# Router logits: transposes that keep two parts apart, replaced by products with a 32x16 matrix

**Trace summary.** The page is one execution under the profiler, slowest core; times in us unless marked ns, Lnnn a source line. Parts: engine busy times, 40 slices in busy tenths (PEclk is TensorE's granted clock), DMA queues, the critical chain, the costliest instruction groups (busy, mean ns, idle before and its releaser), DMA issues.

```text
span 935.9 us, 16792 instructions
## 1 busy us (share of the span) xinstructions
PE 913.9 (98%) x5593; PEld 803.3 (86%) x5594; DVE 462.0 (49%) x756; ACT 326.5 (35%) x765; POOL 288.6 (31%) x310
## 2 busy tenths in 40 slices
PE   9999995999999999999999999999999999999998
PEld 6888872888888888888799999999999999999997
DVE  5888868855517477573064332333333333333223
ACT  5666671444444444444332122112122112121111
POOL 2333353368668588865200000100010011001000
PEclk9999996999999999999999999999999999999999
DMA  7777773656346266354040000100010001000000
GB/s 170 181 182 178 223 263 95 232 181 213 122 148 224 79 224 214 123 164 161 23 136 1 23 23 1 46 12 11 23 34 11 22 25 42 0 0 23 12 1 34
DMA packets 94070, 90.77 MB, mean 97 GB/s; under 512 B 65712, under 2 KB 66160, under 8 KB 94032
## 3 DMA queue, kind: packets, MB, share of 16 engines
q1 hardware_dynamic: 82480, 63.75, 22.9%
q0 software_dynamic: 7808, 19.96, 6.5%
q10 hardware_dynamic: 3744, 6.58, 1.9%
HBM read 74.24 MB, written 16.02 MB: 96 GB/s over the span
## 4 chain that ended last, share of the span: by engine, by line
PE 96%; DVE 2%; ACT 1%; issue 0%; ACTq 0%; DVEq 0%
PE ps L1620 32%; PE ps L1638 16%; PE ps L1519 15%; PE ps L1538 15%; PE ps L1380 4%; PE ps L1358 3%; PE ps L1368 2%; PE ps L1550 2%; PE ps L1334 2%; PE ps L1492 1%; PE ps L1348 1%; PE ps L1436 1%; PE ps L1424 1%; PE ps L1322 1%; PE ps L1597 1%
## 5 line engine op out<-in xcount | busy, mean ns | idle before, releaser
L1620 PE MATMUL ps<-n_t,arena 128*128 (+1 forms) x1728 | 312.8, 335 | 0.0
L1620 PEld LDWEIGHTS ps<-n_t,arena 128*128 128x128 f32 x1728 | 303.4, 188 | 6.1
L1638 PE MATMUL ps<-arena,u_split 128*128 128x512 f32 x648 | 162.8, 395 | 0.9 <-DVE u_split L1257 0.9
L1519 PE MATMUL ps<-arena,x_t 128*128 x600 | 144.5, 397 | 1.0 <-ACT x_t L824 1.0
L1538 PE MATMUL ps<-arena,h_t 128*128 x600 | 143.3, 394 | 1.1 <-DVE h_t L1288 1.1
L1638 PEld LDWEIGHTS ps<-arena,u_split 128*128 128x128 f32 x648 | 119.5, 188 | 23.5 <-ACT u_split L927 1.3
L1519 PEld LDWEIGHTS ps<-arena,x_t 128*128 128x128 f32 x600 | 112.1, 190 | 23.9 <-issue 1.6
L1538 PEld LDWEIGHTS ps<-arena,h_t 128*128 128x128 f32 x600 | 111.0, 188 | 24.1 <-issue 1.5
L1250 DVE TENSOR_TENSOR act_u<-act_u,ps 128x384 f32<-128x384 f32 x72 | 39.8, 552 | 178.1 <-ACT act_u L916 178.1
L1050 DVE TENSOR_TENSOR arena<-stage,arena 128x2048 fp32r<-128x2048 f32 x39 | 117.8, 3020 | 1.3
L1047 DVE CAST arena<-stage 128x2048 fp32r<-128x2048 f32 x39 | 56.4, 1445 | 100.8 <-PE ps L1538 99.3
(11 more groups left out here) (191 smaller groups left out, 901.9 us busy)
## 6 DMA issues: line engine op xcount, KB each, us to landing
stage<-in_moe_w_dram SPq DMA_DIRECT2D x30, 1024.0 KB, 5.2
y_slots<-y_out ACTq DMA_DIRECT2D x25, 256.5 KB, 2.7
x_g<-x_rows SPq DMA_DIRECT2D x18, 256.0 KB, 5.1
v_local<-in_v_dram SPq DMA_DIRECT2D x24, 128.0 KB, 2.8
stage<-in_moe_w_gate_dram SPq DMA_DIRECT2D x3, 1024.0 KB, 5.1
stage<-in_moe_w_val_dram SPq DMA_DIRECT2D x3, 1024.0 KB, 5.0
stage<-in_moe_w_out_dram SPq DMA_DIRECT2D x3, 1024.0 KB, 5.3
qk_in<-in_q_dram SPq DMA_DIRECT2D x24, 96.0 KB
```

Source lines behind the costliest of these rows:

```text
L1519: last = mm_(ps[:, f, :], x_t[:, pa, cc, :], arena[:, bass.ds(off + col, 512)], start=cc == 0 and n == 0, stop=cc == KD - 1 and n == 2)
L1620: last = mm_(ps[:, 2 * n + j % 2, 0:MT], arena[:, col:col + P], rows, start=cc == 0 and i == 0, stop=cc == KD - 1 and i == 2)
L1638: last = mm_(ps[:, 4 + t, :], u_split[:, j % 2, pa, t * P:(t + 1) * P], arena[:, at + pb * CH:at + pb * CH + 512], start=j == 0 and i == 0 ...
```

**Timings so far.**

| | before |
|---|---|
| median of three runs | 937.23 us |
| the profiled execution, its own time | 937.52 us |
| its span in the trace | 935.9 us |
| TensorE matmul busy | 913.9 us (98%) |
| VectorE busy | 462.0 us (49%) |
| ScalarE busy | 326.5 us (35%) |
| GpSimd busy | 288.6 us (31%) |
| TensorE's share of the chain that ended last | 96% |
| VectorE's share of that chain | 2% |

**Reference program.**

```python
# x: 2304 x 512, output of the attention; w_gate and w_output_gate: 512 x 8
logits = x @ w_gate
e_idx = np.argmax(logits, axis=1)
logits_s = logits - logits.max(-1, keepdims=True)
probs = np.exp(logits_s)
probs /= probs.sum(-1, keepdims=True) + 1e-09
gate_w = probs[np.arange(N), e_idx]
eom = 1.0 / (1.0 + np.exp(-(x @ w_output_gate)))
for e in range(E):
    mask = e_idx == e
    h = np.maximum(x[mask] @ w1[e], 0.0)
    ye = h @ w2[e]
    out[mask] = gate_w[mask, None] * eom[mask, e, None] * ye
```

**Modification.** A constant 32x16 matrix `pick` is made on VectorE near the end of the attention, as the sum of two blocks of the identity: it has a one at (i, i) and at (16 + i, i). The transposes of `lg_t` become plain products of each tile of `lg_t` with `pick`, so that 16 columns for each tile reach PSUM, already the sum of the high and the low part. The tile `lg` in SBUF goes, and so do the copy and the addition that filled it; the maximum, the difference and the later product read the sums from PSUM.

```diff
+        pick = c("pick", [4 * E, 2 * E])
...
-        lg = w("lg", [P, NT, 2 * E])
...
+                    dve.wait_ge(cst, 1)
+                    dve.tensor_tensor(pick[:, :], ident[0:4 * E, 0:2 * E], ident[0:4 * E, 2 * E:4 * E],
+                                      ALU.add).then_inc(pick_ready, 1)
...
-                both = ps[:, 6 + half, 0:n * 4 * E].rearrange("p (t a e) -> p t a e", t=n, a=2)
-                link(dve.tensor_copy(lg[:, now, :], both[:, :, 1, :]))
-                link(dve.tensor_tensor(lg[:, now, :], both[:, :, 0, :], lg[:, now, :], ALU.add))
-                link(dve.tensor_reduce(r_max[:, now], lg[:, now, 0:E], AX.X, ALU.max))
-                dve.tensor_tensor(r_rel[:, now, :], lg[:, now, 0:E], wide(r_max[:, now]), ALU.subtract)\
+                lg = ps[:, 6 + half, 0:n * 2 * E].rearrange("p (t e) -> p t e", t=n)
+                link(dve.tensor_reduce(r_max[:, now], lg[:, :, 0:E], AX.X, ALU.max))
+                dve.tensor_tensor(r_rel[:, now, :], lg[:, :, 0:E], wide(r_max[:, now]), ALU.subtract)\
                    .then_inc(rel_ready, 1)
...
-                link(dve.tensor_tensor(r_g[:, now, :], r_hot16[:, at + 1:at + n + 1, :], lg[:, now, E:2 * E], ALU.mult))
+                link(dve.tensor_tensor(r_g[:, now, :], r_hot16[:, at + 1:at + n + 1, :], lg[:, :, E:2 * E], ALU.mult))
...
-                    last = nc.tensor.transpose(ps[:, 6 + bank, at * 4 * E:(at + 1) * 4 * E],
-                                               lg_t[:, t * P:(t + 1) * P], ident[0:4 * E, 0:4 * E])
+                    last = mm_(ps[:, 6 + bank, at * 2 * E:(at + 1) * 2 * E], lg_t[:, t * P:(t + 1) * P], pick[:, :],
+                               start=True, stop=True)
...
             pe.wait_ge(gates_ready, 2)
+            pe.wait_ge(pick_ready, 1)
```

More of the change, by code:

```diff
@@ L285, in build @@
         gates_ready = sem("gates_ready")
+        pick_ready = sem("pick_ready")
         xg_tr_ready = sem("xg_tr_ready")
```

**Predicted.** TensorE was taken to bound the whole span, but to wait for a VectorE chain between the last logits and the first expert. From 937.23 us, -0.68 + 0.05 = -0.63 us gave 936.6 us, range 935.2 to 938.1.

**Effect.** The kernel needs nearly the same time, 0.28% more.

The changed kernel took 939.6 us in the median of 22 runs (936.24 to 942.11); the kernel before took 937.63 us (22 runs, 935.58 to 939.62). The medians are 1.97 us apart. The ratio on record, which is not the quotient of the medians, is 1.0028, with a 95% interval from 1.0019 to 1.0036: slower by about 2.6 us (1.8 to 3.4).

The account below looks back on a forecast made before the run.

Parts of the forecast that it names:

- the change acts on a chain of dependent operations behind the logits: Between the last logits and the first expert, TensorE waits for dependent VectorE operations; the change acts there, -0.63 us in sum.
- So products with 16 columns should cost no more than the transposes did.: On TensorE, the 18 products replacing transposes add nothing: transposes 0.12 us apiece, fp32 products with 65 columns 0.09 us.
- 0.68 us removed.: On VectorE's chain, the second half's copy (0.32 us), addition (0.32 us) and 0.02 us of issue behind each go.
- Reading PSUM.: The maximum, difference and product on VectorE now read PSUM, adding at most 0.05 us for all three.
- Making `pick`.: One short VectorE operation in the attention makes it, beside TensorE's path; no term in the sum.
- Everything moves forward together.: Behind the second half, ranks, slots, gather and first expert move forward; part is lost if the gather lands no earlier.
- The way to a slower end.: Work before the experts meets weight loads or a lower clock differently; first experts over 2 us late, about 939.5 us; 0.07.

**Why the prediction was wrong.**

**The main cause.** The changed kernel is slower because a plain fp32 product is two TensorE instructions where a transpose is one, and each of those two is dearer too. The 18 products were 36 instructions, busy for 4.9 us; the 18 transposes were busy for 2.2 us. With products in place of the transposes and VectorE's copy and addition left in, the stretch from the first logits product to the second half's maximum grew from 17.26 to 19.63 us (+2.37), and the kernel took 941.35 us beside 937.65. The trace of the changed kernel adds it up: four groups of three took 0.77 us each instead of 0.30 (+1.88). Behind the last logits product there stood ScalarE's copy of the last group and its three transposes, 0.94 us, and now the twelve instructions of the last two groups, 1.45 us (+0.51). With VectorE's 0.68 us taken off, 1.7 us are left, and the changed kernel's two traces show 1.59 and 1.58 (the last group's eight logits instructions were 0.09 us shorter).

The second instruction weighs more than the price of one. With transposes kept and VectorE's copy and addition gone the stretch was 16.61 us. With fp32r products, one instruction each, it was 17.11 us (+0.50) and the kernel took 937.3 us. With fp32 products, two instructions each, it was 18.85 us (+1.74 more). One instruction stood for 0.14 us on the chain in fp32r and 0.13 us in fp32, a transpose for 0.10 us.

**What of it lies on the path.** That the change acts on a chain of dependent operations behind the logits was right, but only for VectorE. The groups of turned logits stand between transposes of x and products with the gates on a TensorE that was busy for 15.96 us of the 16 us from 127 to 143 us. There every group is on the path, not only the last. The prediction weighed the saving by its place and the cost not at all, since it took that to be zero.

**"So products with 16 columns should cost no more than the transposes did."** This step failed. It divided the 22.1 us of the attention's fp32 products by the 256 of the row, and got 0.09 us apiece. The 256 are instructions, not products: the code issues four for each unit of the attention, and the chain of waits shows them as eight (0.70 to 0.72 us in the last units). A product thus cost twice that, 0.17 us, and a transpose 0.12 us. The count could be seen in the profile before: 448 such instructions up to 160 us (256 with 72 columns of weights, 192 with 96) for 56 units of four products. So the term of the sum that was put at nothing was the 18 products, and it measured +2.37 us.

The second half of the step, that 16 columns must be cheaper than 65, failed as well. An instruction of the products with `pick` stood for 0.13 us on the chain, one of the attention's with 65 columns for 0.06 to 0.09 us. The number of columns that stream by did not matter: with 32 columns instead of 16, six instructions took 0.78 us instead of 0.77. What was larger is the other operand, the weights: 128 columns of `lg_t` here, 72 or 96 there. This line of the profile before is of the products with 96:

```profile
L1380 PE MATMUL ps<-v_local,probs_t 128*96 128x65 f32 x192 | 19.8, 245 | 0.0
```

By busy time an instruction took 0.09 us with 72 columns of weights (22.1 us for 256), 0.10 us with 96 (19.8 us for 192) and 0.14 us with 128 (4.9 us for 36). A weight load took 186 ns on average with 128 columns against 148 with 72. Transposes of the same 128 columns loaded in 136 ns. That the weight load sets the pace fits these rows, but no run varied it alone, and the products differ in their rows too (32 here, 128 there). The Trainium skill, "FP8 and Floating Point Precision", section "TensorE Precision Notes", says that true fp32 takes four passes through the array; the traces show two instructions a product, and whether each holds two passes no run here shows.

**"0.68 us removed."** Right. With the copy and the addition taken out and the transposes kept, the stretch fell by 0.65 us. The first half's copy and addition were off the path, as foreseen: they ran from 141.58 to 142.23 us before, while TensorE was busy with the last group's logits products.

**Reading PSUM.** Right: the maximum and the difference took 0.24 us each before and after, with the sums in SBUF and in PSUM; the allowance of 0.05 us was not needed.

**Making `pick`.** Right: with `pick` made and used by nothing the kernel took 937.24 us beside 937.65, and the stretch was the same to 0.01 us.

**"Everything moves forward together."** What lies behind the second half moved together, back instead of forward: from the second half's maximum to the first expert's first product there were 16.99 us before (144.70 to 161.69) and 16.97 after (148.40 to 165.37). No part of a gain was lost at the gather.

**The way to a slower end.** The prediction named a later start of the first expert by other weight loads or another clock. The first expert did start later, but 1.6 us of it by TensorE's own work, which that way did not contain. That its figure of about 939.5 us lies beside the measured 939.6 is luck. The clock had a share in single executions: at the end of the attention it cost 1.43 us in one trace of the changed kernel and nothing in the other, and the first expert's 24 products took 7.99 us in the one and 5.72 us in the other.

The timed difference is 2.6 us (1.8 to 3.4) and the stretch explains 1.6 of it. The remaining 0.2 to 1.8 us is not in the stretch, and stays open: with products in place of transposes alone, too, the median rose by 1.3 us more than the stretch (3.70 and 2.37). The execution's mean granted clock was 0.987 in 10 of the 22 runs of the changed kernel and in 3 of the 6 of the one with products alone. It was 0.989 or more in all 29 runs of the kernel before that stood beside the latter, and in all runs of the kernels without products of two instructions. So low-clock executions came with the fp32 products. In the changed kernel all ten took 941.23 to 942.11 us and the other twelve 936.24 to 939.71. At the same mean clock of 0.989 the median was 939.16 us (6 runs), with products alone 940.2 us (3 runs), and with the kernel before 937.85 us (8 of the 29). These are 1.3 and 2.4 us more, near the stretch's 1.6 and 2.4. That points to the low-clock executions for what the stretch leaves over, but roughly: a step of 0.001 in the clock is 0.9 us here, and the kernel with only VectorE's copy and addition gone stood 0.6 us above the kernel before at 0.989 and 0.7 us below it at 0.991. By what way the low-clock executions arise the traces don't show.

**What to carry to other kernels.**

Before a transpose on TensorE is traded for a plain fp32 product, count the instructions of such products in the trace and divide by the calls in the code: a row's count is of instructions, and here one call was two. Where TensorE is busy without a break, instructions added lengthen the path at each place where they stand (here 0.47 us for each group of three, four times over). Work that leaves a short chain on another engine is paid back only at the last place. A fused sum is worth it if the product has one instruction, and even then it saved 0.15 us of the 0.68 us in the stretch here, too little for the timed runs to show.

**What the runs showed of the hardware.**

- A plain fp32 product was two instructions (36 for 18), a transpose of fp32 or an fp32r product one (18 for 18). Three products on the chain took 0.77 us, three in fp32r 0.42 us, three transposes 0.30 us.
- Halving the streamed columns from 32 to 16 changed nothing (0.78 and 0.77 us for six instructions).
- The point at which the granted clock rises differs from one execution to the next. In the changed kernel's two traces it rose between 170 and 171 us, 4.8 us after the first expert's first product, and between 162 and 163 us, ahead of that product; those 24 products took 7.99 and 5.72 us, and 5.72 to 8.22 us over the eight traces. The same twelve warm-up products took 4.49 to 5.30 us. The Trainium skill, "TensorE: Matmul & The Clock Gate", section "What's actually happening", says that the chip's watch over TensorE's activity runs freely and isn't reset by the start of a kernel; the eight traces are in line with that, as the warm-up, which is the same work from 1.3 us on in all of them, ends at different times; the granted clock reads 1.00 there, so these rows don't show the rise itself.
- A short wait of TensorE can be followed by the lower clock in one execution and not in another of the same kernel: from 122 to 126 us the granted clock was 0.57 in one trace of the changed kernel and 1.00 in the other, behind the same short waits for VectorE in the attention.
